# First expert tile prepared by halves, four low weight pieces of expert 0 moved, counts held as 16-bit words

**Profiler page.** One profiled execution on the slowest core, in us unless ns is written; L12 is line 12 of the kernel. 1 busy time (PEld: TensorE's weight loads), 2 busy tenths in 40 slices (PEclk: granted clock), 3 DMA queues, 4 the chain that ended last, 5 costly groups with the idle time before them and its releaser, 6 DMA issues.

```text
span 403.2 us, 7428 instructions
## 1 busy us (share of the span) xinstructions
PE 371.2 (92%) x2792; PEld 344.3 (85%) x2792; DVE 218.5 (54%) x410; ACT 146.4 (36%) x296; POOL 135.4 (34%) x134
## 2 busy tenths in 40 slices
PE   7899999601999999999999999999999999999993
PEld 7788888501999999999999998889988899888993
DVE  6987668568275563737556696973224632233010
ACT  1556667400446373544637364521012310122000
POOL 5999872474506153260615210501100001000010
PEclk9999999955899999999999999999999999999998
DMA  6999950154958767495652702400000000100000
GB/s 195 401 399 387 381 221 2 62 198 146 383 170 343 262 250 286 163 369 180 260 199 78 274 3 51 149 2 20 29 31 0 2 20 21 39 1 2 20 36 24
DMA packets 17017, 61.06 MB, mean 151 GB/s; under 512 B 2128, under 2 KB 9808, under 8 KB 14672
## 3 DMA queue, kind: packets, MB, share of 16 engines
q10 hardware_dynamic: 2592, 29.89, 19.7%
q1 hardware_dynamic: 11952, 22.72, 16.3%
q0 software_dynamic: 2432, 7.92, 5.1%
HBM read 49.42 MB, written 11.10 MB: 150 GB/s over the span
## 4 chain that ended last, share of the span: by engine, by line
PE 86%; POOL 3%; DMA 2%; issue 2%; DVE 2%; SPq 2%; ACT 1%; DVEq 0%; ACTq 0%; POOLq 0%
PE bank L1233 24%; PE bank L1235 24%; PE bank L1234 23%; POOL xsort L523 3%; PE bank L1154 2%; PE bank L1182 2%; PE bank L1176 2%; PE bank L1195 2%; DMA vn<-in_rows_v 2%; PE bank L1213 1%; PE bank L1206 1%; PE bank L1245 1%; PE bank L1228 1%; PE bank L1164 1%; DVE split L373 1%
## 5 line engine op out<-in xcount | busy, mean ns | idle before, releaser
L368 ACT CAST split<-raw 128x1024 fp32r<-128x1024 f32 (+1 forms) x60 | 59.3, 1006 | 0.0
L1233 PE MATMUL bank<-xT,split 128*128 128x256 f32 x192 | 55.2, 287 | 3.8 <-DVE xT L936 3.8
L373 DVE TENSOR_TENSOR split<-raw,split 128x1024 fp32r<-128x1024 f32 (+1 forms) x40 | 53.1, 1349 | 3.6 <-DMA xsort<-X,cpos 1.8
L1235 PE MATMUL bank<-xT,split 128*128 128x256 f32 x192 | 55.0, 286 | 0.0
L1234 PE MATMUL bank<-xT,split 128*128 128x256 f32 x192 | 55.0, 286 | 0.0
L602 POOL DMA_INDIRECT out<-orow,cpos x12 | 11.7, 974 | 127.1 <-DVE orow L1065 127.1
L373 POOL TENSOR_TENSOR split<-raw,split 128x1024 fp32r<-128x1024 f32 (+1 forms) x20 | 46.8, 2363 | 11.4 <-ACT split L368 11.3
L1233 PE MATMUL bank<-split,h2T 128*128 128x384 f32 x144 | 48.6, 338 | 0.0
L1235 PE MATMUL bank<-split,h2T 128*128 128x384 f32 x144 | 48.2, 335 | 0.0
L1234 PE MATMUL bank<-split,h2T 128*128 128x384 f32 x144 | 48.2, 334 | 0.0
L729 ACT ACTIVATE h2T<-bank 128x512 fp32r<-128x512 f32 x36 | 21.5, 598 | 72.8 <-PE bank L1235 70.7
(11 more groups left out here) (163 smaller groups left out, 683.4 us busy)
## 6 DMA issues: line engine op xcount, KB each, us to landing
raw<-in_wexp ACTq DMA_DIRECT2D x16, 1536.0 KB, 9.1
tin<-in_rkT SPq DMA_DIRECT2D x12, 512.0 KB, 6.9
kr<-in_rows_kr SPq DMA_DIRECT2D x12, 384.0 KB, 7.5
raw<-in_wch ACTq DMA_DIRECT2D x2, 2304.0 KB, 9.5
xsort<-zeros SPq DMA_DIRECT2D x8, 388.0 KB
X<-xsort SPq DMA_DIRECT2D x8, 388.0 KB, 6.1
ysort<-yrow POOLq DMA_DIRECT2D x8, 388.0 KB, 7.2
X<-ysort SPq DMA_DIRECT2D x3, 776.0 KB, 6.1
```

Of the source, the lines that this page charges most:

```text
L368: act.copy(hi, src).then_inc(s_hi, 1)
L373: eng.tensor_tensor(lo, src, hi.bitcast(F32), ALU.subtract).then_inc(s_lop if c < POOL_CK else s_lod, 1)
L1233: pe.matmul(dst, stationary[0], moving[0], start=first, stop=False)
L1235: return pe.matmul(dst, stationary[1], moving[0], start=False, stop=last)
```

**Timings so far.**

| | us |
|---|---|
| median of 3 runs | 405.65 (405.03 to 409.16) |
| span of the profiled execution | 403.2 |
| TensorE busy in it | 371.2 (92%) |
| VectorE busy | 218.5 (54%) |
| ScalarE busy | 146.4 (36%) |
| GpSimd busy | 135.4 (34%) |
| TensorE, window 80 to 97 us | 2.28 busy, mean granted clock 0.51 |
| TensorE, window 97 to 115 us | 14.41 busy, mean granted clock 0.80 |
| TensorE, whole span | mean granted clock 0.97 |

**Task.**

```python
for t in range(S):                                   # attention
    cur = einsum('bhd,bhe->bhde', u[None] * kt, vt)
    y[:, :, t] = einsum('bhd,bhde->bhe', rt, state + cur)
    state = w[None, :, :, None] * state + einsum('bhd,bhe->bhde', kt, vt)
...
for b in range(B):                                   # 8 experts, D = 384, F = 1024
    prev_e = -1
    for s in range(S):
        fresh_e = int(np.argmax(logits[b, s]))
        if s == 0 or local_gate[b, s] < 0.5:
            e = fresh_e
        else:
            e = prev_e if prev_e >= 0 else fresh_e
        prev_e = e
        ...
        h = np.maximum(x[b, s] @ w1[e], 0.0)
        out[b, s] = p[e] * (h @ w2[e])
...
xn = (x - mu) / np.sqrt(var + 1e-06) * g_ln          # MLP, F2 = 1536
out = x + np.maximum(xn @ w_ch1, 0.0) @ w_ch2
```

**Patch.** Four things are changed. The first tile's rows are loaded, transposed, copied and split in two halves of 128 rows, each with a semaphore of its own. GpSimd makes its two low weight pieces of expert 0 in the last two chunks of attention, not after the scatters. VectorE makes pieces 4 and 5 behind the low part of the first rows, and TensorE waits for them only between the first and the second product of that tile. The counts are 16-bit words.

```diff
...
 F32R = mybir.dt.float32r
 BF16 = mybir.dt.bfloat16
 I32 = mybir.dt.int32
+U16 = mybir.dt.uint16
 ALU = mybir.AluOpType
 ACT = mybir.ActivationFunctionType
 AX_X = mybir.AxisListType.X
...
         M_TILES, M_MORE, M_BEHIND, M_GROUP = 0, E, E + 1, E + 2
         M_ROWS, M_ENDS = 2 * E, 3 * E
         assert M_GROUP + NG <= M_ROWS
-        meta = sb("meta", [1, M_ENDS + E], I32)
+        meta = sb("meta", [1, M_ENDS + E], U16)
 
         gcol = sb("gcol", [P, KD])
         x2 = X[:, :, 0:D]
...
         s_ends = sem("ends_of_experts_rows")
         s_fill = sem("tail_filled")
         m_in = sem("moe_rows_in")
-        m_first = sem("moe_first_rows_in")
+        m_first = [sem(f"moe_first_rows_in{h}") for h in range(WT)]
+        m_half = sem("moe_first_half_transposed")
+        m_halfh = sem("moe_first_half_hi")
         m_c = sem("moe_row_copied")
         m_t = sem("moe_transposed")
         m_xh = sem("moe_xT_hi")
...
             sp.wait_ge(s_fill, 16)
             sp.wait_ge(s_scat, 16 * NT)
 
-            sp.dma_start(xrow[:], xsort[0:MT, 0:D].rearrange("(h p) d -> p h d", p=P)).then_inc(m_first, 16)
+            for h in range(WT):
+                sp.dma_start(xrow[:, h, :], xsort[h * P:(h + 1) * P, 0:D]).then_inc(m_first[h], 16)
             sp.sem_inc(m_in, 16)
 
             def load_rows(n, start):
...
                     need(pool, s_u, i - B + 1)
                     pool.tensor_tensor(ks[b][:].rearrange("p n (a d) -> p (n a) d", a=2)[:, :, 0:Dh], kr[i % RING][:, 0],
                                        wnT.rearrange("p (h d) -> p h d", h=H)[:, :, 0:Dh], ALU.mult).then_inc(s_ks, 1)
+                if NT - POOL_CK <= i < NT:
+                    split_lo(pool, 0, i - NT + POOL_CK)
                 j = i - 2
                 if 0 <= j < NT - B:
                     b = j % B
...
                     late_constants()
             for ph in range(NPH):
                 scatter(ph)
-            for c in range(POOL_CK):
-                split_lo(pool, 0, c)
 
             pool.sem_inc(m_free, 2)
             tiles, before, rows, _, more = expert_regs(pool, True)
...
 
             act.wait_ge(s_st, NT - B)
             act.wait_ge(s_rk, NT)
+            act.wait_ge(m_half, 1)
+            act.copy(xT[:, 0, :, 0:P], bank[0][:, 0:D].rearrange("p (q t) -> p q t", q=KD)).then_inc(m_halfh, 1)
             act.wait_ge(m_t, 2)
-            xT_hi()
+            act.copy(xT[:, 0, :, P:MT], bank[1][:, 0:D].rearrange("p (q t) -> p q t", q=KD)).then_inc(m_xh, 1)
             for e in range(E):
                 def tile(i, starts, ends=False):
                     n = before[e] + i
...
             dve.drain().then_inc(s_meta, 1)
 
             dve.wait_ge(s_scat, 16 * NT)
-            for c in range(POOL_CK, CK):
+            for c in range(POOL_CK, CK - 2):
                 split_lo(dve, 0, c)
 
             dve.sem_inc(m_y, XR)
             tiles, before, _, behind, more = expert_regs(dve)
 
+            def half_lo(h):
+                q = slice(h * P, (h + 1) * P)
+                return dve.tensor_tensor(xT[:, 1, :, q], bank[h][:, 0:D].rearrange("p (q t) -> p q t", q=KD),
+                                         xT[:, 0, :, q].bitcast(F32), ALU.subtract)
+
             def xT_lo():
                 for h in range(WT):
-                    q = slice(h * P, (h + 1) * P)
-                    last = dve.tensor_tensor(xT[:, 1, :, q], bank[h][:, 0:D].rearrange("p (q t) -> p q t", q=KD),
-                                             xT[:, 0, :, q].bitcast(F32), ALU.subtract)
+                    last = half_lo(h)
                 last.then_inc(m_x, 1)
 
             def stats(t):
...
                 gain(t)
                 xn_lo(t)
 
+            dve.wait_ge(m_halfh, 1)
+            half_lo(0)
             dve.wait_ge(m_xh, 1)
-            xT_lo()
+            half_lo(1).then_inc(m_x, 1)
+            split_lo(dve, 0, CK - 2)
+            split_lo(dve, 0, CK - 1)
             for e in range(E):
                 def relu_lo(n, x):
                     q = slice(x * FU, (x + 1) * FU)
...
             pe.sem_inc(m_o, WT)
             tiles, before, _, behind, more = expert_regs(pe)
 
+            def half_transpose(h):
+                for q in range(KD):
+                    last = pe.transpose(bank[h][:, q * P:(q + 1) * P], xrow[:, h, q * P:(q + 1) * P], ident[:])
+                return last
+
             def moe_transpose():
-                for h in range(WT):
-                    for q in range(KD):
-                        last = pe.transpose(bank[h][:, q * P:(q + 1) * P], xrow[:, h, q * P:(q + 1) * P], ident[:])
-                last.then_inc(m_t, 1)
+                half_transpose(0)
+                half_transpose(1).then_inc(m_t, 1)
 
             def product(dst, stationary, moving, first, last):
 
...
                     last = pe.transpose(bank[t % 2][:, q * P:(q + 1) * P], xn[t % 2][:, q * P:(q + 1) * P], ident[:])
                 last.then_inc(f_t, 1)
 
-            pe.wait_ge(m_first, 16)
-            moe_transpose()
+            pe.wait_ge(m_first[0], 16)
+            half_transpose(0).then_inc(m_half, 1)
+            pe.wait_ge(m_first[1], 16)
+            half_transpose(1).then_inc(m_t, 1)
             for e in range(E):
                 ws = split[e % 2]
                 w1h = [ws[:, i, 0:KD * F].rearrange("p (j f) -> p j f", j=KD) for i in range(2)]
...
                         moe_transpose()
 
                     pe.wait_ge(m_y, n + XR)
+                    if e == 0:
+                        pe.wait_ge(s_lod, CK - POOL_CK)
                     second(n, 0, range(KF // 2))
                     if not ends:
                         second(n, 0, range(KF // 2, KF))
...
                         normed_transpose(3)
                         second(n, 1, range(KF * 5 // 8, KF))
 
-                split_done(pe, e)
+                if e == 0:
+                    pe.wait_ge(s_lop, POOL_CK)
+                    pe.wait_ge(s_lod, 1)
+                else:
+                    split_done(pe, e)
                 if e < E - 1:
                     with pe.Fori(0, tiles[e]) as i:
                         tile(i)
```

**Estimate beforehand.** TensorE was taken to bound the kernel outside the handover from attention to the experts, where it stands idle. The sum was 405.65 - 3.1 + 0.9 = 403.4 us, range 401.4 to 405.9.

**Effect.** Change in run time: +0.69%.

| | before | after |
|---|---|---|
| median, us | 406.61 (20 runs) | 409.38 (20 runs) |
| ratio to before | 1 | 1.0069, 95% interval 1.0052 to 1.0087 |
| span of the profiled execution, us | 403.2 | 408.2 |
| TensorE busy, us | 371.2 | 375.4 |

The account below looks back on a forecast made before the run.

Parts of the forecast that it names:

- VectorE was held by GpSimd's subtractions, and freeing it starts the first product 3.1 us earlier: Handover from attention to experts: without GpSimd's pieces there, VectorE's two take 2.4 us; first product starts about 3.1 us earlier.
- GpSimd's pieces cost 0.9 us in attention: Attention: GpSimd's moved pieces, 2.32 us each, can hold VectorE and delay routing and scatters, put at 0.9 us.
- The 16-bit counts cost nothing, as registers are loaded while the rows are under way: Register loads before the experts: 16-bit counts put at nothing, since registers are loaded while rows are still under way.
- Each microsecond taken from the handover moves the end by one: Handover from attention to the experts, where TensorE stands idle: each microsecond taken away should move the end by one.

**Why the prediction was wrong.**

The prediction said 403.4 us, 3.1 won at the first product and 0.9 lost in attention, counted from 405.65, the median of three runs. The changed kernel took 409.38 us against 406.61, slower where faster was forecast.

**The main cause.** The change won 3 us at the first product and lost more at the next rows: SyncE's load of expert 1's first rows (388 KB) fell behind ScalarE's load of expert 2's weights (3 MB). In the kernel before it was issued 0.61 us ahead of the weights, and the copy of the rows began 3.75 us later. In the changed kernel it was issued 1.45 us behind them and took 10.56 us to land, and TensorE waited 4.90 us and then ran at the lower clock. With SyncE's register load moved ahead of its waits, which puts the rows first again and leaves all the rest of the change, the kernel took 402.76 us; with the weights made to wait for the rows it took 403.86 us, both against 406.05 of before.

**VectorE was held by GpSimd's subtractions, and freeing it starts the first product 3.1 us earlier.** Right: VectorE's piece that had taken 4.11 us is gone, two pieces took 2.36 us, and the first product came at 97.76 instead of 100.58, 2.82 us earlier. Counted from GpSimd's state update in attention it came after 41.61 us instead of 44.65, which is 3.04.
**GpSimd's pieces cost 0.9 us in attention.** Wrong in size: they cost nothing. VectorE was held once, but that did not reach the scatters. From GpSimd's state update at 55.93 us to the first scatter at 75.30 it took 19.37 us before, and 19.36 after (56.15 to 75.51). Three further kernels, two with the pieces there and one without, have 19.36 or 19.37.

**The 16-bit counts cost nothing, as registers are loaded while the rows are under way.** This is a step that failed. It holds for TensorE, ScalarE and VectorE, whose loads grew by 1.2 to 1.8 us without a wait after them. It does not hold for SyncE, which loads its registers after it has issued the first rows, and has then to issue the next ones. There 0.97 became 2.06 us. With the 16-bit counts alone the kernel before took 407.46 us against 406.05, and the load of expert 1's first rows fell 0.45 us behind the weights; TensorE waited 1.41 us for them.

**Each microsecond taken from the handover moves the end by one.** This is the step that failed most. It took everything after the first product as TensorE's own work. TensorE also needs the next tile's rows, and these did not come earlier: their copy began at about 112.5 us, 9.7 us later than before (102.82). The profiled executions add up so: -2.82 at the first product, +0.3 because that product ran longer at the low clock (4.01 us instead of 3.37, at 0.21 instead of 0.12 us for each of its matmuls), +4.90 of waiting, +0.9 for six transposes at the low clock (1.54 against 0.66), and about +1.9 for 13 matmuls of the second product at 0.32 instead of 0.17 us. That is +5.2; the transposes of the next tile start 5.15 us later (133.63 against 128.48), and the spans differ by 5.0. In the runs' medians the difference is 2.8: the profiled execution of the kernel before is a short one (403.2, where 19 others have spans of 403.0 to 408.6). That the kernel before also loses the race in some of its runs, its lead being only 0.61 us, would fit its spread (404.65 to 410.26, against 402.31 to 403.17 with the registers early), but no trace here shows such a run. Even with the rows in time not each microsecond reaches the end. With SyncE's registers loaded early the first product came 2.35 us earlier than before and the transposes behind it 1.70, as TensorE stayed at the low clock for 4.86 us of that product instead of 3.37.

**What stays open.** Three things made SyncE late beside the counts: a second issue for the first rows (0.44), a later last scatter (0.44) and a slower fill (0.50). None was tried by itself, nor was the changed kernel with 32-bit counts, so it isn't shown whether the rows would be first again with the wider counts alone. By the sum they would be issued at about 100.4 (101.52 - 1.09), still 0.4 behind the weights at 100.07. What set how long TensorE stayed at the low clock at the start of the first product (3.37 to 5.50 us in five profiled executions) is not shown.

Why the rows behind the weights take 7 us more was not isolated, but the queues show how they went. In the changed kernel, issued at 101.52 us, they had no packet between 102 and 104 us, while 51 of the weights moved; from 106 to 110 us 116 packets of rows and of the zeros behind them moved beside 120 of the weights; and 408 from 110 to 112.5. Before, 270 went from 100 to 102 us, beside 15 of the weights. The profile's queues give an estimate: 29.89 MB in 2592 packets on ScalarE's queue are 11.5 KB each, 22.72 MB in 11968 on SyncE's are 1.9 KB each. If the engines took one packet of each queue in turn from the start, 256 rows would need as long as they and 256 pieces of 12 KB, 3.5 MB together, 8.6 us at the 408 GB/s that the changed kernel moved between 103 and 109 us. The Trainium skill, "DMA: Bandwidth & Descriptors", section "Queues, rings and completion order", says that each DMA engine goes round between the queues it has work for, a packet at a time. The 116 beside 120 packets agree with that; the first microseconds without a packet of the rows are not in the estimate, and what causes them is not shown.

**What to carry to other kernels.**

Where a small load that the next stage waits for and a large one that nobody needs soon are issued by two engines at nearly the same time, read from the trace by how much the small one leads, and make the order certain. Here that is done by letting SyncE load its registers while it would only wait. When a change starts TensorE earlier, look at what it asks for next and whether that comes earlier too. A queue that only issues DMAs has a critical path of its own, and its register loads count: 1.09 us more of them were the largest part of a lateness of 2.45 us, which was followed by a wait of 4.90.

**What the runs showed of the hardware.**

- Loading ten counts into registers took 0.97 us on SyncE from 32-bit words and 2.06 us from 16-bit words (2.07 in the kernel before with 16-bit counts alone); on TensorE's queue 1.27 and 3.09. The load of three counts was not slower (0.68 and 0.66).
- The copy of 388 KB of rows began 3.75 us after the issue of their load when that was 0.6 or 0.8 us ahead of 3 MB on another queue. Issued 1.45 us behind it, the load alone took 10.56 us.
- While both queues had work, from 106 to 110 us, the DMA engines took 116 packets of about 1.5 KB from one and 120 of about 11 KB from the other.
- TensorE's granted clock fell to half after the wait of 4.90 us in the changed kernel: 0.53 between 112 and 115 us, 0.50 between 115 and 118, which is the 1.2 GHz of its two levels. After the wait of 1.41 us with the counts alone it stayed at 1.00 in the same stretches.
- At the start of the first product TensorE's granted clock was 0.50 in every trace, and its matmuls stayed at the slower pace for 3.37, 4.01, 4.65, 4.86 and 5.50 us in five kernels that differ only in what comes ahead of it and beside it.
